# Sparse attention and two dense layers on one core: tokens cut into five blocks across batches instead of four batches

## What was changed

The tokens of all batches are put in one row of 2304 and cut into five blocks of 320, 512, 512, 512 and 448. Attention work is cut to match: a job is one pair of heads and the part of a block that lies in one batch, so a block that crosses from one batch into the next has two jobs a pair, and a head's K and V are loaded and split once for each job (64 heads in all, 32 before). The 144 tiles stay; 20 of them are in the first block, then 32, 32, 32 and 28. The 20 tiles of the first block run alone at first (LEAD ticks); the tiles of block n+1 are spread over the first 58 of the 64 ticks of block n's layers. A tick is one unit of weights, 12 matmuls of 320, 448 or 512 tokens, so weights are loaded and split five times (320 units, 256 before). K's and Q's low parts are both made on GpSimd (Q's was on VectorE), the test for empty rows moves to GpSimd and, like the sums of rows, is done for two tiles at a time; the transposed tile's small part is evicted with the rest in one instruction on ScalarE, and there is one buffer for it. All loops are unrolled in the program.

```diff
+SPAN = 448
+BLOCKS = (320, 512, 512, 512, 448)
+STARTS = tuple(sum(BLOCKS[:n]) for n in range(len(BLOCKS)))
...
+def cut(block):
+    parts, at, end = [], STARTS[block], STARTS[block] + BLOCKS[block]
+    while at < end:
+        stop = min(end, (at // S + 1) * S)
+        parts.append((at // S, at % S, stop - at, at - STARTS[block]))
+        at = stop
+    return parts
...
+JOBS = [Job(n, a, *part) for n in range(len(BLOCKS)) for a in range(PAIRS) for part in cut(n)]
...
+HEAD_TILES = sum(JOBS[tile.job].block == 0 for tile in TILES)
+LEAD = HEAD_TILES + 10
+TICKS = LEAD + len(BLOCKS) * SLOTS + 1
+BUSY_SLOTS = 58
...
+def score_tick(t):
+    block = JOBS[TILES[t].job].block
+    here = [i for i, tile in enumerate(TILES) if JOBS[tile.job].block == block]
+    if block == 0:
+        return t
+    return LEAD + (block - 1) * SLOTS + (t - here[0]) * BUSY_SLOTS // len(here)
...
+            def lower_qk(h):
+                x = h % 2
+                pool.wait_ge(k_hi_ready, h + 1)
+                nc.gpsimd.tensor_tensor(k_lo[:, x], k_raw[x][:], f32(k_hi[:, x]),
+                                        ALU.subtract).then_inc(k_lo_ready, 1)
+                rows = q_st[x][D:P, q_slots(h)]
+                pool.wait_ge(q_hi_ready, h + 1)
+                pool.wait_ge(k_lo_ready, h + 1)
+                nc.gpsimd.tensor_tensor(rows, q_raw[x][D:P, 0:JOBS[h // 2].length], f32(rows),
+                                        ALU.subtract).then_inc(q_lo_ready, 1)
...
+            def empty_rows(pair):
+
+                cols = slice(2 * pair % PROBS, 2 * pair % PROBS + 2)
+                pool.wait_ge(edge_ready, 2 * pair + 2)
+                if pair >= 2:
+                    pool.wait_ge(flat_ready, pair - 1)
+                nc.gpsimd.tensor_tensor(above[:, cols], edge[:, cols, 1], top[:, cols],
+                                        ALU.subtract).then_inc(above_ready, 1)
...
+                else:
+                    for p in SHARE_AT[tick]:
+                        empty_rows(p)
+                    for h in SPLIT_QK_AT[tick]:
+                        lower_qk(h)
+                    for h in SPLIT_V_AT[tick]:
+                        lower_v(h)
+                    now = slot_of(tick)
+                    if now and now[0] + 3 < len(BLOCKS) * SLOTS:
+                        lower_unit(now[0] + 3)
...
+            def unit(g, n, st, k):
+                slot, size = g % RING, slice(0, BLOCKS[n])
+                group = group_of(g)
+                out = bank_of(group)[:, size]
+                pe.wait_ge(w_lo_ready, g + 1)
+                if group >= BANKS and (k < FC or k % 2 == 0):
+                    pe.wait_ge(bank_free, group - BANKS + 1)
+                if k < FC:
+                    x_hi, x_lo, ready = (x1_hi, x1_lo, x1_ready) if st < 2 else (x2_hi, x2_lo, x2_ready)
                     for c in range(DC):
...
+                        if k == 0 and st % 2 == 0:
+                            pe.wait_ge(ready, n * DC + c + 1)
+                        last = three(out, slot, c, x_hi[:, c, size], x_lo[:, c, size], c == 0, c == DC - 1)
...
+            for tick in range(TICKS):
+                if tick < LEAD:
...
+                else:
+                    for t in SCORE_AT[tick]:
+                        score_tile(t)
+                    for h in VALUE_AT[tick]:
+                        times_v(h)
+                    now = slot_of(tick)
+                    if now:
+                        unit(*now)
+                    for t in TURN_AT[tick]:
+                        turn(t)
```

More of the change, by code:

```diff
@@ L24 @@
+from collections import namedtuple
 from contextlib import ExitStack
@@ L99 @@
[L99 to L141, removed]
@@ L144, in splits_due @@
[L144 to L170, removed]
@@ new lines @@
+assert sum(BLOCKS) == TOKENS and REM * 2 == P and DC == PAIRS
+Job = namedtuple("Job", "block pair batch q0 length off")
+Tile = namedtuple("Tile", "job x part")
+def cut(block):
[6 more added lines that the diff above has]
+JOBS = [Job(n, a, *part) for n in range(len(BLOCKS)) for a in range(PAIRS) for part in cut(n)]
@@ new lines, with tiles_of @@
+TILES = []
+for number, job in enumerate(JOBS):
+    whole, rest = divmod(job.length, P)
+    TILES += [Tile(number, 0, j) for j in range(whole)]
+    TILES += [Tile(number, None, whole)] if rest else []
+    TILES += [Tile(number, 1, j) for j in range(whole)]
+HEADS = 2 * len(JOBS)
+assert max(job.length for job in JOBS) == SPAN
+def tiles_of(job, x):
+    return [t for t, tile in enumerate(TILES) if tile.job == job and tile.x in (x, None)]
+FIRST_TILE = [tiles_of(h // 2, h % 2)[0] for h in range(HEADS)]
@@ new lines, in choose, with later, later_head @@
+def choose(tile, lead, busy):
+    return lead if tile < HEAD_TILES else busy
+def later(series, lead, busy, odd=(0, 0)):
+    ticks = []
+    for t, tick in enumerate(series):
+        tick += choose(t, lead, busy) + t % 2 * choose(t, *odd)
+        ticks.append(max([tick] + ticks[-1:]))
+    return ticks
+def later_head(series, lead, busy):
+    ticks = []
+    for h, tick in enumerate(series):
+        ticks.append(max([tick + choose(FINAL_TILE[h], lead, busy)] + ticks[-1:]))
+    return ticks
@@ new lines @@
+TOP = later(SCORE, 0, 0)
+EXPO = later(TOP, 0, 0)
+MASK = later(EXPO, 0, 0)
+SHARE = MASK[1::2]
+NORM = later([SHARE[t // 2] for t in range(len(TILES))], 1, 1, (0, 0))
+TURN = later(NORM, 1, 1, (1, 2))
+UPPER = later(TURN, 0, 0)
+LOWER = later(UPPER, 0, 1)
+VALUE = later_head([LOWER[FINAL_TILE[h]] for h in range(HEADS)], 1, 1)
+CORR = later_head(VALUE, 1, 0)
+ADD = later_head(CORR, 1, 0)
+CHUNK = []
+for n in range(len(BLOCKS)):
+    for a in range(PAIRS):
+        final = max(h for h in range(HEADS) if JOBS[h // 2][:2] == (n, a))
+        CHUNK.append(max(ADD[final] + (0 if n == 0 else 1), LEAD + (n - 1) * SLOTS + 25 if n else 0))
@@ new lines, with slot_of, group_of, second_buffer @@
+UPPER_AT, CORR_AT = at_ticks(UPPER), at_ticks(CORR)
+SPLIT_QK_AT, SPLIT_V_AT = at_ticks(SPLIT_QK), at_ticks(SPLIT_V)
+def slot_of(tick):
+    g = tick - LEAD
+    if not 0 <= g < len(BLOCKS) * SLOTS:
+        return None
+    return g, g // SLOTS, g // UNITS % STAGES, g % UNITS
+def group_of(g):
+    stage, k = divmod(g, UNITS)
+    return stage * (FC + DC) + (k if k < FC else FC + (k - FC) // 2)
+def second_buffer(t):
+    return t < HEAD_TILES and t % 2 == 1
+def score_before(t):
+    if t <= HEAD_TILES:
+        return t - 2 if t >= 2 else None
+    return t - 1
@@ L189, in build @@
+def build(nc, q_in, k_in, v_in, weights, tau, yT):
     with ExitStack() as ctx:
@@ new lines, in tile_columns, with parts_of @@
+        def tile_columns(t, x):
+            tile = TILES[t]
+            h = 2 * tile.job + x
+            if tile.x is None:
+                return slice(SPAN - REM, SPAN + REM) if x == 0 else slice(0, P)
+            first = q_slots(h).start + tile.part * P if x == 0 else P + tile.part * P
+            return slice(first, first + P)
+        def parts_of(t, store, chunks, rows=slice(0, P)):
+            tile = TILES[t]
+            cols = slice(tile.part * P, tile.part * P + (REM if tile.x is None else P))
+            if tile.x is None:
+                return store[rows, :, chunks, cols]
+            return store[rows, tile.x, chunks, cols]
@@ L331, in build, with turned_as @@
+        def turned_as(t, columns, rows=slice(0, P)):
+            if TILES[t].x is None:
+                return turned[rows, columns].rearrange("p (k x q) -> p x k q", x=2, q=REM)
+            return turned[rows, columns].rearrange("p (k q) -> p k q", q=P)
         block = ctx.enter_context(nc.Block())
@@ L353, in load_unit, with load_v @@
+            def load_v(h):
+                job, x = JOBS[h // 2], h % 2
+                if h >= 2:
+                    sp.wait_ge(v_lo_ready, h - 1)
+                sp.dma_start(v_raw[x][:], v_in[job.batch, 2 * job.pair + x]).then_inc(v_loaded[x], 16)
             def load_unit(unit):
                 slot = unit % RING
-                sp.dma_start(w_raw[:, slot], weights[unit]).then_inc(w_loaded[slot], 16)
-            load_qk(0, 0, 0, first=True)
-            load_v(0, 0, 0, first=True)
@@ L359, in _ @@
-            load_qk(0, 1, 1)
+                if unit >= RING:
+                    sp.wait_ge(w_lo_ready, unit - RING + 1)
+                sp.dma_start(w_raw[:, slot], weights[unit % SLOTS]).then_inc(w_loaded[slot], 16)
+            for h in range(2):
+                load_qk(h)
+                load_v(h)
             for unit in range(RING):
                 load_unit(unit)
-            with sp.Fori(0, PAIRS) as a:
-                load_v(a, 1, 2 * a + 1)
-                load_qk(a + 1, 0, 2 * a + 2)
-                load_qk(a + 1, 1, 2 * a + 3)
-                load_v(a + 1, 0, 2 * a + 2)
@@ L367, in _ @@
-            load_v(PAIRS, 1, 2 * PAIRS + 1)
-            def stage(n, st, base, attention, last):
-                for j in range(UNITS):
-                    if not (last and j + RING >= UNITS):
```

(189 more changed lines are left out.)

781 lines of the change are left out of this document (281 added, 500 removed), and 22 rows, old and new, of tables (lower, mask, norm, pv).

## What the kernel has to compute

```python
def _attn_ref(q, k, v, tau):                      # q, k, v: 4 batches, 8 heads, 576 tokens, 64 wide
    scale = 1.0 / np.sqrt(q.shape[-1])
    scores = scale * np.matmul(q, k.transpose(0, 1, 3, 2))
    thresh = np.max(scores, axis=-1, keepdims=True) - tau
    scores = np.where(scores >= thresh, scores, -1000000000.0)
    scores = scores - np.max(scores, axis=-1, keepdims=True)
    attn = np.exp(scores)
    attn = attn / (np.sum(attn, axis=-1, keepdims=True) + 1e-09)
    return np.matmul(attn, v)

x = attn_out.transpose(0, 2, 1, 3).reshape(2304, 512)
h = x @ moe_w_in;  g = h * np.clip(h + 3.0, 0.0, 6.0) / 6.0;  x = g @ moe_w_out     # 512 -> 2048 -> 512
h = x @ moe2_w_in; r = np.maximum(h, 0.0);                    y = (r * r) @ moe2_w_out
```

## The kernel as it stood

| | before |
|---|---|
| time, median of 3 runs | 1218.01 us (1217.98 to 1218.61) |
| span of the profiled execution | 1216.0 us |
| TensorE matmuls (PE) | 1117.1 us busy, 92%, 8080 matmuls |
| TensorE weight loads (PEld) | 1081.1 us, 89% |
| VectorE (DVE) | 891.9 us, 73% |
| ScalarE (ACT) | 728.1 us, 60% |
| GpSimd (POOL) | 433.4 us, 36% |
| HBM read, written | 92.73 MB, 4.72 MB |

### Its profile

One profiled execution on the slowest core, in us unless ns is written; L12 is line 12 of the kernel. 1 busy time (PEld: TensorE's weight loads), 2 busy tenths in 40 slices (PEclk: granted clock), 3 DMA queues, 4 the chain that ended last, 5 costly groups with the idle time before them and its releaser, 6 DMA issues.

```text
span 1216.0 us, 24288 instructions
## 1 busy us (share of the span) xinstructions
PE 1117.1 (92%) x8080; PEld 1081.1 (89%) x8080; DVE 891.9 (73%) x2111; ACT 728.1 (60%) x1435; POOL 433.4 (36%) x331
## 2 busy tenths in 40 slices
PE   4667689999999989999999989999999999999999
PEld 3556589999999989999989989899889999999999
DVE  5898868788988868787888968787897974243332
ACT  4667766575756747485666747576665756254341
POOL 0111243332333433343333333343333435444442
PEclk9977789999999999999999999999999999999999
DMA  3121132322224242332323243232322333233221
GB/s 93 36 50 50 44 97 64 102 68 78 87 65 108 75 125 67 86 87 77 84 78 101 59 122 101 78 87 80 87 58 87 86 109 100 74 87 88 87 81 64
DMA packets 57514, 99.05 MB, mean 81 GB/s; under 512 B 11824, under 2 KB 20272, under 8 KB 57392
## 3 DMA queue, kind: packets, MB, share of 16 engines
q1 hardware_dynamic: 52784, 92.76, 27.3%
q10 hardware_dynamic: 4608, 4.72, 1.2%
HBM read 92.73 MB, written 4.72 MB: 80 GB/s over the span
## 4 chain that ended last, share of the span: by engine, by line
PE 44%; DVE 31%; issue 15%; ACT 8%; DMA 1%; ACTq 1%; DVEq 1%; SPq 0%
PE bank L833 11%; PE bank L835 11%; PE bank L834 11%; DVE stat L597 6%; DVE g_lo L737 5%; PE scores L800 4%; PE pv L827 3%; DVE p_lo L643 3%; DVE stat L603 3%; DVE stat L609 2%; ACT prob L457 2%; PE turned L815 2%; ACT g_hi L550 2%; DVE g_raw L716 2%; DVE stat L623 2%
## 5 line engine op out<-in xcount | busy, mean ns | idle before, releaser
L408 POOL TENSOR_TENSOR w_lo<-w_raw,w_hi 128x512 fp32r<-128x512 f32 x256 | 348.9, 1374 | 533.7 <-ACT w_hi L452 533.6
L833 PE MATMUL bank<-g_hi,w_hi 128*128 128x288 f32 x1024 | 307.1, 300 | 7.9 <-DVE g_raw L716 4.5
L833 PE MATMUL bank<-x_hi,w_hi 128*128 128x288 f32 x1024 | 306.9, 300 | 4.1 <-DVE g_raw L716 2.3
L835 PE MATMUL bank<-x_hi,w_lo 128*128 128x288 f32 x1024 | 301.6, 295 | 0.0
L835 PE MATMUL bank<-g_hi,w_lo 128*128 128x288 f32 x1024 | 301.6, 295 | 0.0
L834 PE MATMUL bank<-x_lo,w_hi 128*128 128x288 f32 x1024 | 301.5, 294 | 0.0
L834 PE MATMUL bank<-g_lo,w_hi 128*128 128x288 f32 x1024 | 301.4, 294 | 0.0
L833 PEld LDWEIGHTS bank<-g_hi,w_hi 128*128 128x128 f32 x1024 | 192.2, 188 | 10.3 <-issue 5.2
L833 PEld LDWEIGHTS bank<-x_hi,w_hi 128*128 128x128 f32 x1024 | 192.4, 188 | 7.7 <-DVE g_raw L716 4.5
L457 ACT ACTIVATE prob<-scores,stat 128x576 f32<-128x576 f32 x128 | 94.9, 741 | 170.0 <-DVE stat L603 169.8
L452 ACT ACTIVATE w_hi<-w_raw 128x512 fp32r<-128x512 f32 x256 | 153.2, 622 | 68.9 <-PE bank L835 39.6
(11 more groups left out here) (73 smaller groups left out, 1802.3 us busy)
## 6 DMA issues: line engine op xcount, KB each, us to landing
w_raw<-weights SPq DMA_DIRECT2D x256, 256.0 KB, 2.7
qk_raw<-qkT SPq DMA_DIRECT2D x68, 288.0 KB, 4.4
yT<-y_out ACTq DMA_DIRECT2D x32, 144.0 KB, 2.1
v_raw<-v_main SPq DMA_DIRECT2D x34, 128.0 KB, 2.2
v_raw<-v_rem SPq DMA_DIRECT2D x68, 16.0 KB, 2.1
tau_in<-tau SPq DMA_DIRECT2D x1, 0.5 KB, 2.6
```

Of the source, the lines that this page charges most:

```text
L408: nc.gpsimd.tensor_tensor(w_lo[:, slot], w_raw[:, slot], f32(w_hi[:, slot]), ALU.subtract).then_inc(w_lo_ready, 1)
L833: nc.tensor.matmul(out, w_hi[:, slot, i], moving_hi, start=first, stop=False)
L835: return nc.tensor.matmul(out, w_lo[:, slot, i], moving_hi, start=False, stop=last)
```

## Timing with the edit

Faster: a run takes 3.0% less time than it did.

The changed kernel takes 1180.97 us (1179.46 to 1181.95, four runs) against 1217.99 us, a ratio of 0.9695 with a 95% interval of 0.9682 to 0.9709: 37 us faster. The profiled execution has a span of 1179.1 us.

What follows compares the result with a forecast made beforehand. TensorE was taken to bound the kernel wherever the layers run; 105 (attention alone) + 783 (layers' matmuls) + 196 (tiles beside them) + 35 (idle) + 30 (dense first block) + 10 (ends) = 1159 us, predicted as 1160, range 1130 to 1200.

Steps and rivals of the forecast that it cites:

- 10 for the ends: Layers with attention beside them: 10 us added to the sum for the ends.
- less VectorE work a tile: Attention alone: paired statistics and no Q split leave VectorE less work a tile than before, when a tile took 5 us.
- The stretch alone: Attention alone before the layers: shortened from 36 tiles to 20, from 180 us to 105 with fill and drain, 75 saved.
- The price of a tile beside the layers: TensorE beside the layers: 8.4 matmuls of 132 ns and five transposes in 0.46 us, 1.58 us a tile, 196 for 124.
- Matmuls of 320, 512 and 448 tokens: Layers' matmuls, 3840 instead of 6144: part of each is fixed; 145, 225 and 199 ns, 783 us in all.
- Idle time: TensorE in the layers: its idle time stays at the old 4%, 35 us.
- The first block: 320 tokens beside 32 tiles, too dense: TensorE needs 111 + 50 us, and 30 us are added.
- ScalarE's load and GpSimd's: First block: ScalarE carries 64 weight splits, 32 tiles and twice the head splits; GpSimd 64 x 1.34 us of weights plus heads.
- more weight traffic and splits stay hidden: Whole kernel: the added weight traffic and splits stay hidden; no term in the sum.
- The forecast's strongest way to slower: Four dense blocks: engines chained each tick, single buffers, GpSimd's empty-row test; TensorE waits 13%, 100 us idle, 1235 us; slower 0.08.

## Looking back

### Why the prediction was right, and where its terms were off

The forecast was 1160 us with a range of 1130 to 1200; the kernel took 1180.97. The direction and the range held, and the gain was 37 us instead of 58.

That the sum came so near is partly luck. To see its terms apart, TensorE's time is added up from the trace, for each instruction up to the next start, with waits left out. The stretch of attention alone came out as forecast. The layers' matmuls took 818 us instead of 783, and the 124 tiles beside them 212 instead of 196, together 51 us more. TensorE's idle time in the layers was 43 us, where 75 had been given (35 for waits as before, 30 for the dense first block, 10 for the ends), 32 us less.

**The main cause of the gain** is the shorter stretch in which attention runs alone and TensorE has little to do: 165.1 us for 36 tiles before, 104.7 us for 20 tiles after, 60.4 us less. That it is the number of tiles is shown by the blocks in mirrored order (448 tokens first, 320 last): there 28 tiles ran alone and took 134.5 us, 3.7 us more for each tile. Continued at that rate, an estimate, 36 tiles would take 104.7 + 16 x 3.73 = 164 us, what they took before. Of the 60.4 us the layers gave 23.5 back: TensorE's time for attention beside them rose from 179 to 212 us with 16 more tiles, its time for their matmuls fell from 832 to 818, and its waits rose by 4.

By the same estimate the paired statistics and the Q split moved to GpSimd gained nothing in the stretch alone, though the forecast counted on less VectorE work a tile. VectorE's small operations from a tile's threshold to its share took 925 ns a tile there before and 946 after: the sum of the rows and the share (made from its inverse) are now done once for two tiles, but took 0.62 and 0.66 us each, and 18 of these 20 end within 25 ns after a K, Q or V subtraction on GpSimd.

**The stretch alone, forecast as 105 us: right, 104.7.** Its saving was not: the forecast gave 75 us, reading the old stretch as 180 us and 5 us a tile from two windows that ran past its end. The first matmul of the layers starts at 165.1, so a tile cost 4.6 us, and the layers took 1051 us before, not 1038. The step matters for the story, not for the sum, which was built up from the new program's parts.

**The price of a tile beside the layers, forecast as 1.58 us of TensorE: right where TensorE never waited, low elsewhere.** In the block of 512 tokens with TensorE busy throughout, 28 tiles took 44.5 us, 1.59 each. In the other two blocks of 512 it was 1.78 and 1.68 us, and 1.71 over all 124 tiles.

**Matmuls of 320, 512 and 448 tokens, forecast as 145, 225 and 199 ns: too low at 512, and at 320 in the first block of the layers.** From start to start those of 512 tokens took 233 to 235 ns, 20 us more over three blocks of 768. At 448 they took 203 ns. At 320 they took 147 ns at full clock, where the mirrored order puts them last, but 162 ns in the first block, beside 32 tiles, at a mean clock of 0.94, 13 us more than the forecast's 111. Part of the time of a matmul is fixed, as it said, but fewer and longer ones saved 14 us of matmul time (832 to 818) instead of 30.

**Idle time, forecast as 4% as before: too much for the blocks of 512.** TensorE was idle there for 6.4 us in all (241.0 - 237.1, 235.6 - 233.1 and 0), where some 28 us had been allowed, if the 35 are shared out by length. Against these 22 us stand the 20 us of matmuls and 10 us of tiles, and the three blocks came out some 8 us over the forecast.

**The first block, forecast at 30 us over its TensorE work: the largest miss.** This is the block of 320 tokens that stands beside the next block's 32 tiles. With 111 us of matmuls, 50 us for the tiles, the 30 and its share of idle time it was to take about 198 us; it took 215.4. Of the 21 us by which the whole was missed, 17 are here. The waiting was not what was mis-sized: TensorE was idle for 33.4 us, where some 37 had been allowed. Its own work took 182.0 us instead of 161. The forecast priced that work at full clock, but the granted clock was 0.94 in this block, which an estimate (6% of 215.4 us) puts at some 13 us. In the trace each of the six spells at 1.2 GHz that begin in the block stands behind a wait, so the waits cost more than their own length.

The suspicion that the block is too dense was right: put in the mirrored order, so that 448 tokens stand beside the 32 tiles and 320 tokens at the end, the kernel took 1163.47 us, and the first block only 7 us longer than before for 128 tokens more. With 320 tokens the block is not held by TensorE's work but by how fast 32 tiles pass from scores to probabilities.

**Why that chain is slow there: the forecast named ScalarE's load and GpSimd's; it is mostly VectorE, held up by GpSimd's reads.** TensorE's waits in this block are nearly all for VectorE (14.3 us at the product with V, 8.3 at the transposes). With ScalarE's weight splits cut to a small piece in this block it took 6.4 us less. With GpSimd's cut in the same way it took 17.5 us less, 197.9 us. And with GpSimd kept just as busy, 145.6 us, by fills that write and do not read, it took 11.5 us less, 203.9. In the last two VectorE's threshold of a tile fell from 494 to 221 ns. So 11.5 of the 17.5 us hang on VectorE's operations being made to wait while GpSimd reads; the other 6.0 came only with less work for GpSimd. A part of each gain is the clock, which stood at 0.94 in this block, at 0.96 with ScalarE's splits cut short or with the fills, and at 0.98 with GpSimd's splits cut short. In waits alone ScalarE's shorter splits saved 2.1 us, the fills 6.9 and GpSimd's shorter splits 8.3. The forecast said that more weight traffic and splits stay hidden: the traffic did (122.7 MB read instead of 92.7, and TensorE waited for a weight's low part once, 2.5 us), the splits did not.

The Trainium skill, SBUF — State Buffer, section "Who interferes with whom", says that a VectorE instruction with two inputs in SBUF contends with a GpSimd instruction that reads SBUF, and not with one that only writes it. The runs here agree: 494 ns beside subtractions, 221 ns beside fills.

**What stays open.** With GpSimd's splits cut short the first block still took 197.9 us, against some 164 us of TensorE work (768 matmuls at 147 ns and 32 tiles at 1.58 us). The product with V placed a tick later brought 6.7 us, and moved most waits to the mask and the gate. In all of these kernels GpSimd went on splitting K, Q and V. VectorE's sum of the rows and share still took 659 ns each beside the fills, 31 of 32 ending with a K or Q subtraction. What that costs, and how the rest divides between it, the single score and transpose buffers and the order inside a tick, was not tried.

**The forecast's strongest way to slower**, 100 us of TensorE idle time in the four dense blocks, did not come: it was 39.8 us (33.4 + 6.4), nearly all in the first. Waits along that chain are what the first block had; that GpSimd's reads would stretch VectorE's small operations was not in the forecast. The 1235 us do not follow from it either: 100 us in place of the 35 in the sum make 1224.

### What to carry to other kernels

Where work without matmuls runs alone ahead of matmul work, cutting the pieces so that less of it must run alone pays about what a piece costs alone less what it costs TensorE beside the matmuls (here 3.7 and 1.7 us a tile). The piece that hides it must be long enough for it: here 448 tokens first and 320 last took 1163 us, and 320 first and 448 last 1181, since a first piece of 320 tokens was over in less TensorE time than its 32 tiles needed to pass through the other engines. A wait can cost TensorE more than its length: in that first block its own work took 182 us at a mean clock of 0.94, and 173 us at 0.98 with fewer waits. When VectorE is late though it is not full, look at the mean time of its smallest operations beside GpSimd's reads: two numbers a row took 494 ns instead of 221, and they stood in the chain.

### What the runs showed of the hardware

- A VectorE operation on two numbers a row that reads two operands besides its scalar took 0.22 us alone and 1.07 us in one instance of the changed kernel while GpSimd's subtraction ran, ending with it (at 168.49 and 168.46 us); the mean over the first block was 494 ns, and 221 ns with fills in place of GpSimd's weight subtractions. The sum of the rows and the share, of the same size, took 659 ns in that run too, where 31 of 32 ended within 25 ns after a K or Q subtraction. In the last block, with no attention, the gate's low part took 1069 ns at 448 tokens, longer than the 752 ns of 576 tokens in the last batch before; both are two-operand subtractions. Each of the 32 at 448 tokens ended 0.48 us after the GpSimd weight split that ran when it began; most of those at 576 tokens began before the split beside them. The two groups:

```profile
L650 DVE TENSOR_TENSOR g_lo<-g_raw,g_hi 128x448 fp32r<-128x448 f32 x32 | 34.2, 1069 | 20.7 <-ACT g_hi L513 20.7
```

```profile
L737 DVE TENSOR_TENSOR g_lo<-g_raw,g_hi 128x576 fp32r<-128x576 f32 x20 | 15.0, 752 | 1.6 <-ACT g_hi L550 1.5
```

  The delay cost nothing there, since TensorE was busy for 156.1 of the block's 159.3 us.

- A GpSimd fill of 128x512 float32 took 525 ns and one of 128x960 took 900; a subtraction cut to 128x16 took 342 ns on average over the block (a few full units among them), not the 150 that had been assumed.

- TensorE's granted clock was 0.50 (1.2 GHz) in spells that stood behind its waits: in the changed kernel it worked for 0.63 of 3 us (213 to 216), and from 217 to 219 us it was busy throughout at 0.50.
